# Attention score tiles of a step issued together, weight strips regrouped, first and last pair reordered

## What was changed

In the steady loop both score tiles of step i+2 are issued one right behind the other, ahead of the transposes of step i, instead of one ahead of them and one behind. The scores of step 7 move out of the loop, to a place behind the transposes of step 4 and ahead of the values of step 3. VectorE's copy of the first pair's transposed sinks (`copy_sinks(0)`) moves ahead of the masking of step 6. At the end of attention the first projection moves from ahead of the transposes of step 23 to behind those of step 22. The weight strips are loaded and split with other pairs: strip 2 with pair 0 instead of 1, strip 3 with pair 5 instead of 2, the others as they were.

```diff
-STRIPS_OF = ((0, 1), (2,), (3,), (), (), (4,), (5, 6), (7,))
+STRIPS_OF = ((0, 1, 2), (), (), (), (), (3, 4), (5, 6), (7,))
...
                 if p + 2 < PAIRS:
                     load_keys(p + 2)
+                if p == 0:
+                    load_strip(2)
                 spread_inverses(p)
...
             fused_low(3)
+            copy_sinks(0)
             mask_group(6)
             copy_group(3)
-            copy_sinks(0)
             copy_group(4)
...
             turn_group(4)
+            score_group(7)
             weigh_keys(3)
             for i in range(FIRST_STEADY, STEPS):
-                if i + 2 < STEPS:
-                    score_tile(i + 2, 0)
-                if i == STEPS - 1:
+                if FIRST_STEADY < i < STEPS - 2:
+                    score_group(i + 2)
+                turn_group(i)
+                if i == STEPS - 2:
                     project("k", 0, 0, "masked", 2 * T * PAIRS)
-                turn_group(i)
-                if i + 2 < STEPS:
-                    score_tile(i + 2, 1)
                 weigh_keys(i - 1)
                 if i % GROUPS == GROUPS - 1:
                     turn_sinks(i // GROUPS)
```

## The computation

```python
# q, k, v: (2, 8, 768, 64); n_sink = 4, window = 128
scores = scale * np.matmul(q, k.transpose(0, 1, 3, 2))
rel = pos[:, None] - pos[None, :]
keep = (pos[None, :] < n_sink) | ((rel >= 0) & (rel < window))
scores = np.where(keep, scores, -1000000000.0)
scores = scores - np.max(scores, axis=-1, keepdims=True)
a = np.exp(scores)
a = a / (np.sum(a, axis=-1, keepdims=True) + 1e-09)
x = np.matmul(a, v)          # (2, 8, 768, 64) -> (2, 768, 512), the input of the experts
...
q = x @ wq[e]; k = x @ wk[e]; v = x @ wv[e]     # experts, e = 0..3
...
```

## The kernel as it stood

| what | value |
|---|---|
| time, median of 3 runs | 350.32 us (350.13 to 350.92) |
| profiled execution, its own time | 350.17 us |
| its span in the profile | 347.9 us |
| PE busy over the span | 338.9 us (97%) |
| PE's share of the chain that ended last | 95% |
| granted TensorE clock | 1.00 |
| from 40 to 90 us: PE busy | 50.0 of 50 us |
| from 40 to 90 us: VectorE (DVE) busy | 36.5 of 50 us |
| from 40 to 90 us: ScalarE (ACT) busy | 37.7 of 50 us |
| from 40 to 90 us: GpSimd (POOL) busy | 38.1 of 50 us |

### Its profile

The page is one execution under the profiler, slowest core; times in us unless marked ns, Lnnn a source line. Parts: engine busy times, 40 slices in busy tenths (PEclk is TensorE's granted clock), DMA queues, the critical chain, the costliest instruction groups (busy, mean ns, idle before and its releaser), DMA issues.

```text
span 347.9 us, 7109 instructions
## 1 busy us (share of the span) xinstructions
PE 338.9 (97%) x2640; PEld 285.7 (82%) x2640; DVE 185.4 (53%) x587; ACT 163.4 (47%) x464; POOL 120.6 (35%) x142
## 2 busy tenths in 40 slices
PE   7898999999999999999999999999999999999996
PEld 3576666666798898799988888999988889999886
DVE  2993677777334665846175665975578000355000
ACT  3864588877415556546355575541144115111111
POOL 5581677974806035410001478680022000000000
PEclk9999999999999999999999999999999999999999
DMA  8750665564231100000000133320000210000111
GB/s 286 275 177 7 213 220 197 194 219 150 71 106 33 32 1 2 2 1 2 2 0 2 32 95 90 105 62 0 2 0 4 88 60 30 2 1 0 49 74 60
DMA packets 13809, 25.64 MB, mean 74 GB/s; under 512 B 1648, under 2 KB 6096, under 8 KB 13776
## 3 DMA queue, kind: packets, MB, share of 16 engines
q1 hardware_dynamic: 13776, 25.20, 22.1%
HBM read 22.00 MB, written 3.19 MB: 72 GB/s over the span
## 4 chain that ended last, share of the span: by engine, by line
PE 95%; ACT 2%; DVE 1%; issue 1%; DVEq 0%; ACTq 0%
PE banks L1518 14%; PE banks L1287 13%; PE banks L1288 13%; PE banks L1289 13%; PE banks L1307 7%; PE banks L1356 6%; PE banks L1444 6%; PE banks L1416 6%; PE banks L1399 6%; PE banks L1469 3%; PE banks L1325 3%; PE banks L1365 2%; PE banks L1540 1%; ACT Pa L576 1%; PE banks L1425 1%; PE banks L1334 1%
## 5 line engine op out<-in xcount | busy, mean ns | idle before, releaser
L576 ACT ACTIVATE Pa<-Pa,NMa 128x132 f32<-128x132 f32 x96 | 37.6, 395 | 7.5 <-DVE NMa L888 7.0
L665 ACT ACTIVATE Pb<-Pb,NM 128x128 f32<-128x128 f32 (+5 forms) x48 | 31.7, 661 | 19.0 <-DVE NM L1033 19.0
L1144 DVE SCALAR_TENSOR_TENSOR G<-banks,g_col,b_row 128x384 f32<-128x384 f32 x16 | 9.9, 618 | 51.2 <-PE banks L1518 50.5
L1033 DVE CUSTOM_DVE_ANT_0 Pb<-banks,causal 128x128 f32<-128x128 f32 (+5 forms) x48 | 27.7, 621 | 14.9 <-PE banks L1399 14.8
L1518 PE MATMUL banks<-w_sgL,vnH 128*128 128x384 f32 x96 | 32.4, 338 | 0.0
L1307 PE MATMUL banks<-kd,qd 64*128 64x260 f32 (+1 forms) x192 | 30.5, 407 | 1.4 <-DVE NMa L888 1.0
L714 ACT ACTIVATE gH<-G 128x384 fp32r<-128x384 f32 x16 | 8.4, 525 | 43.0 <-DVE G L1147 43.0
L888 DVE CUSTOM_DVE_ANT_0 Pa<-banks,win 128x132 f32<-128x132 f32 x96 | 23.8, 290 | 8.4 <-PE banks L1307 7.6
L518 POOL TENSOR_TENSOR yS<-RI,gate_w 128x768 f32<-128x768 f32 x4 | 5.9, 1479 | 53.3 <-DVE RI L1056 53.3
L1416 PE MATMUL banks<-ident,Pb 128*128 128x128 f32 x168 | 23.2, 276 | 0.0
L1307 PEld LDWEIGHTS banks<-kd,qd 64*128 64x128 f32 x192 | 14.5, 185 | 10.3 <-issue 4.4
(11 more groups left out here) (177 smaller groups left out, 930.5 us busy)
## 6 DMA issues: line engine op xcount, KB each, us to landing
kd<-in_kT SPq DMA_DIRECT2D x8, 396.0 KB, 4.4
qd<-in_qT SPq DMA_DIRECT2D x8, 384.0 KB, 5.3
va<-in_v SPq DMA_DIRECT2D x8, 384.0 KB, 3.7
R<-inverses SPq DMA_DIRECT2D x16, 192.0 KB, 3.3
out<-O SPq DMA_DIRECT2D x11, 256.0 KB, 2.0
raw<-in_w_sgT SPq DMA_DIRECT2D x9, 256.0 KB, 2.7
w_in_raw<-in_w_in SPq DMA_DIRECT2D x2, 1024.0 KB, 8.7
raw<-in_w_b SPq DMA_DIRECT2D x8, 193.0 KB, 3.4
```

Source lines behind the costliest of these rows:

```text
L576: nc.scalar.activation(Pa[s][:, h, t, 0:BLK], Pa[s][:, h, t, 0:BLK], ACT.Exp, bias=NMa[:, s, h, t:t + 1], scale=-1.0, accum_out=RSa[:, s, ...
L665: nc.scalar.activation(Pb[e][t][:, :], Pb[e][t][:, :], ACT.Exp, bias=NM[:, e, t:t + 1], scale=-1.0, accum_out=RS[:, 2 * duo + e, t:t + 1]) ...
L1033: nc.vector.tensor_tensor_reduce(out=o, in0=i0, in1=m, scale=-SCALE, scalar=3.0e38, op0=ALU.add, op1=ALU.min, accum_out=NM[:, e, t:t + 1]) ...
```

## Expected

The prediction took TensorE to bound the kernel in attention. Savings of 3.4, 1.4 and 1.1 us, together 5.9, less 0.4 us given back, led to 344.8 us, range 342.8 to 347.2.

## Timing with the edit

Faster: a run takes 1.1% less time than it did.

The changed kernel took 346.48 us in the median of 20 runs, the kernel before 350.86 us in 20 runs beside them. The ratio is 0.9891, 95% interval 0.9872 to 0.9910: 0.9% to 1.3% faster (the two medians alone would give 0.9875). The time is inside the range of the prediction, and 1.7 us above its likeliest time. One execution of the changed kernel, at 824.08 us, counts as slow and is not in the ratio. The profiled execution took 347.73 us, with a span of 345.7 us. In four of the 20 executions, this one among them, the mean TensorE clock was 0.995; they took 347.35 to 348.43 us. In the others it was 0.999 or 1.000, also in three that took 348.18, 348.98 and 350.27 us, so the clock does not account for all of the spread.

The account below looks back on a forecast made before the run.

Parts of the forecast that it names:

- Joined tiles: Steps 7 to 23 of attention: two score tiles issued together save TensorE some 0.2 us a step, about 3.4 us.
- VectorE would give some back: Steady steps: the second tile waits for the preceding mask earlier, and VectorE has little slack in shorter steps; 0.4 us off.
- Copied sinks first: First pair: step 2's values wait 1.4 us for sinks copied behind step 6's masks; copying first frees nearly all.
- the first wait for the copied pair: Start of attention: TensorE's 0.55 us wait for ScalarE's copy of a finished pair, to be filled by step 7's scores.
- Two waits of 0.55 us: Both ends of attention: TensorE's waits for ScalarE's copy of a finished pair get filled, saving 1.1 us.
- Moving the strips only relieves GpSimd: Middle pairs of attention: loading and splitting weight strips with other pairs eases GpSimd off the path; no gain counted.
- strongest way to the other side: VectorE's scores-to-masks chain ends last, idling TensorE 0.4 us in 17 steps: 6.8 us back, 351.2 us; chance of slower 0.04.

## Afterwards

### Why the prediction was right, and where it fell short

The direction and the range were right: 344.8 us was forecast (342.8 to 347.2), 346.48 measured against 350.86 before. The main cause of the gain is the joining of the two score tiles of a step: it saves TensorE 0.20 us a step, and with the tiles of 16 steps apart again a version of the changed kernel took 2.7 us longer. The main cause of the shortfall is that the first projection, moved forward and reached sooner, waited 2.0 us for weight strip 5 (the sixth of the eight). The prediction didn't foresee that wait; its range held because it reached 2.4 us above the likeliest time.

- **Joined tiles, forecast at 0.2 us a step and 3.4 us in all: right.** Three steps took 8.71 us instead of 9.31. With the wait for the strip removed, putting the tiles of 16 steps apart again cost 2.7 us of the time (347.78 against 345.10 us; 16 times 0.20 is 3.2). By the rows the score matmuls split the array's rows (`64*128`), the transposes take the whole (`128*128`) and the values half of its columns (`128*64`), so a step now has three changes of shape instead of four. The Trainium skill (TensorEngine Tiling (Array Packing), Key Properties) says that changing the tiling mode drains TensorE; the 0.20 us a step that went with one change agree, though no run tells a drain from another cost of the change.
- **VectorE would give some back, 0.4 us: too much.** The profile of the changed kernel shows no wait of the joined scores for VectorE's masks behind 30 us.
- **Copied sinks first, 1.4 us, and the first wait for the copied pair, 0.55 us: right, by the trace.** Both waits are gone. Up to the transposes of step 22 TensorE was 5.41 us ahead, where 3.4, 1.4 and 0.55 us make 5.35. No run took these two parts alone.
- **"Two waits of 0.55 us ... are filled by the scores of step 7 and by the projection": the step that failed, for the second one.** The projection is not free to fill a gap; it needs the first six weight strips split. Before, strip 5 was ready 1.96 us ahead of it. The change brought TensorE to it 6.8 us sooner (85.0 us at the end of the transposes, against 91.74), but GpSimd to the end of strip 5 only 2.9 us sooner (86.91 against 89.78), because that split stands behind the load of the last pair's values, and that load had itself waited about 1 us in the queue behind the load of another strip. 1.96 + 2.87 - 6.77 is about -1.9 us, and the wait was 2.04. In the profiled execution the clock was then at half and the projection took 1.61 us more, so that 3.65 us were lost in all. With strip 3 split with pair 1 and strips 4 and 5 with pair 5, which takes the wait away, the kernel took 345.10 us, 5.7 us under the kernel before; with strips 3 to 5 one pair sooner, 345.09 us. The forecast gain was 5.5 us, close to what is measured without the wait.
- **"Moving the strips only relieves GpSimd ..., off the path": wrong, though the time hides it.** With the strips where they were before, and all else changed, TensorE came to step 22 1.1 us later, behind sums that GpSimd's splits had delayed; so the new grouping did help TensorE. But it also put the splits of strips 3 and 4 with the same pair, and the load of the last pair's values waited about 1 us for the second of them. The time was 346.45 us with the old grouping, against 346.48, since TensorE then waited 0.9 us for strip 5 instead of 2.0.

The "strongest way to the other side", a chain through VectorE that idles TensorE in every step, did not come about. A limit of another kind is close, however, now that a pair takes 8.71 us: in three of the variants the queries of a pair landed late, by up to 1.05 us.

What stays open: the intervals of the change (0.9872 to 0.9910) and of the version with strip 3 at pair 1 (0.9803 to 0.9878) still overlap, so the size of the loss, 1.4 us between the medians, is less sure than its place. How much of it is clock was not separated: only four of the 20 executions of the changed kernel show a lowered mean clock, and no profile shows how long the others waited; with the idle stretch filled by matmuls of no use the projection ran at full clock, but the time was no better (346.82 us).

### What to carry to other kernels

When work is moved forward to fill a gap of the engine that bounds the kernel, list all that the moved work needs, and subtract the whole gain from the slack of each: here 2.0 us of slack met an arrival 6.8 us sooner, while the producer came only 2.9 us sooner. Speeding up the bounding engine also moves every producer that isn't paced by it closer to the path, so read for the last consumer of each when it was ready, not only that it was ready. Matmuls that split the array alike are worth issuing back to back: joining two such groups saved 0.2 us a step here.

### What the runs showed of the hardware

- In the profiled execution of the changed kernel TensorE's clock was at half (0.50 granted) behind an idle stretch of 2.04 us, until about 90.5 us, which cost 1.61 us on twelve matmuls. Behind idle stretches of 1.36 us (kernel before, at 32 us) and 0.90 us (strips as before) it stayed at 1.00. The Trainium skill (TensorE: Matmul & The Clock Gate, Part 1) says that the array has two levels, 1.2 and 2.4 GHz, and that a lack of activity brings the lower; the trace agrees with both.
- The clock can also fall near a kernel's start, and not in every profile: from 8 to 10 us it was 0.50 with the idle stretch filled and 1.00 in the changed kernel, whose code is the same up to there. TensorE had waited 1.03 us for masks shortly before in both, but 0.62 us for queries, ahead of that, only where the clock fell.
